# Phi's positive part as q plus max(-q, 0), added by GpSimd, in an attention and two-MLP kernel

## What was changed

ScalarE's `positive_q` is gone. GpSimd gets `phi_line`, which adds q to max(-q, 0), and so makes max(q, 0) in `phi`. It runs ahead of `round_vm` of the same pair, and for the first pair ahead of the loop. As ScalarE's exponential overwrites `phi_exp`, it now waits until `phi_line` has read it.

```diff
@@ GpSimd
+            def phi_line(p):
+                u = p % 2
+                pool.wait_ge(q_negated, p + 1)
+                if p >= 2:
+                    pool.wait_ge(turned[TAIL], p - 1)
+                q = nat[:, u, QT * P:2 * QT * P].rearrange("p (t c) -> p t c", t=QT)
+                pool.tensor_tensor(phi[:, u], q, phi_exp[:, :, :], ALU.add).then_inc(phi_line_done, 1)
...
             pool.tensor_scalar(qk[:, 0, 0:EDGE], qk[:, 0, 0:EDGE], -0.125, 1.0, ALU.mult, ALU.mult).then_inc(q_scaled, 1)
+            phi_line(0)
             for g in range(1, PAIRS + 2):
...
                 if is_pair(g - 2):
                     phi_by_z(g - 2)
+                if is_pair(g - 1) and g >= 2:
+                    phi_line(g - 1)
                 if is_pair(g - 1):
                     round_vm(g - 1)
@@ ScalarE
-            def positive_q(p):
-                u = p % 2
-                if p >= 2:
-                    act.wait_ge(turned[TAIL], p - 1)
-                q = nat[:, u, QT * P:2 * QT * P].rearrange("p (t c) -> p t c", t=QT)
-                act.activation(phi[:, u], q, ACT.Relu).then_inc(phi_line_done, 1)
-
             def exp_q(p):
-                act.wait_ge(q_negated, p + 1)
+                act.wait_ge(phi_line_done, p + 1)
                 act.activation(phi_exp[:, :, :], phi_exp[:, :, :], ACT.Exp, scale=-1.0).then_inc(phi_exp_done, 1)
...
             negative_q(0)
-            positive_q(0)
             exp_q(0)
...
-                if is_pair(g - 2) and g > 2:
-                    positive_q(g - 2)
                 if is_pair(g - 2) and g > 2:
                     exp_q(g - 2)
```

## The computation

```python
def phi(x):
    return np.where(x > 0, x, np.exp(x) - 1.0) + 1.0

# q, k, v: (4, 8, 576, 64); M_prev: (4, 8, 64, 64); z_prev: (4, 8, 64)
scores = scale * np.matmul(q, k.transpose(0, 1, 3, 2))     # causal mask, softmax over keys -> a
local = np.matmul(a, v)
q_p = phi(q)
mem_ret = np.einsum('bhsd,bhde->bhse', q_p, M_prev)
mem_norm = np.einsum('bhsd,bhd->bhs', q_p, z_prev)[..., None] + 1e-06
g = 1.0 / (1.0 + np.exp(-beta))[None, :, None, None]
attn = g * mem_ret / mem_norm + (1 - g) * local

x = attn in rows of 512                                    # 2304 tokens
h = x @ w_in;   x = elu(h) @ w_out                         # 512 -> 2048 -> 512
h = x @ w_in2;  out = (h * clip(h + 3, 0, 6) / 6) @ w_out2
```

## Baseline

| | us |
|---|---|
| median of 3 runs | 1027.25 (1025.92 to 1027.73) |
| the profiled execution, its own time | 1028.52 |
| its span in the trace | 1026.7 |
| busy in the span: TensorE | 1010.9 (98%) |
| VectorE | 630.0 (61%) |
| ScalarE | 320.1 (31%) |
| GpSimd | 173.6 (17%) |
| busy from 140 to 160 us (20 us of attention): TensorE | 19.58 |
| ScalarE | 18.98 |
| VectorE | 17.12 |
| GpSimd | 14.89 |

### One profiled run, no edit

How to read it: one execution, slowest core, us unless ns; L and a number is a source line. 1 busy time by engine, 2 the same in 40 slices (tenths; PEclk the granted TensorE clock), 3 DMA queues, 4 the chain that set the end, 5 groups by cost and what they waited for, 6 DMA issues and landing times.

```text
span 1026.7 us, 13936 instructions
## 1 busy us (share of the span) xinstructions
PE 1010.9 (98%) x5184; PEld 818.8 (80%) x5184; DVE 630.0 (61%) x1170; ACT 320.1 (31%) x744; POOL 173.6 (17%) x255
## 2 busy tenths in 40 slices
PE   6999999999999999999999999999999999999998
PEld 3776666678888888888998888888888888888897
DVE  4888888888664344434455566755655655555565
ACT  5999999985222101201212223001000100100000
POOL 6577878770000000000000000000000000000000
PEclk8999999999999999999999999999999999999999
DMA  5344344312330000000000232000000100100010
GB/s 185 125 155 134 130 144 154 115 44 74 103 103 1 1 1 1 0 0 0 1 1 1 63 102 82 21 1 25 17 0 0 41 0 0 41 0 0 0 42 21
DMA packets 22162, 49.50 MB, mean 48 GB/s; under 512 B 5200, under 2 KB 5344, under 8 KB 22112
## 3 DMA queue, kind: packets, MB, share of 16 engines
q1 hardware_dynamic: 21968, 48.84, 14.4%
q10 hardware_dynamic: 144, 0.00, 0.0%
HBM read 44.04 MB, written 4.79 MB: 48 GB/s over the span
## 4 chain that ended last, share of the span: by engine, by line
PE 85%; ACT 7%; DVE 5%; POOL 1%; issue 1%; DMA 0%; POOLq 0%; DVEq 0%; ACTq 0%
PE ps L601 38%; PE ps L615 19%; PE ps L623 19%; ACT prob L748 3%; PE ps L486 2%; DVE x_all L1054 2%; PE ps L525 1%; PE ps L557 1%; ACT x_low L754 1%; PE ps L531 1%; DVE pt_lo L1021 1%; DVE neg_max L1007 1%; ACT phi_exp L796 1%; PE ps L489 1%; DVE x_all L1061 1%
## 5 line engine op out<-in xcount | busy, mean ns | idle before, releaser
L601 PE MATMUL ps<-x_hi,w 128*128 128x512 f32 (+1 forms) x1280 | 362.7, 368 | 0.0
L601 PEld LDWEIGHTS ps<-x_hi,w 128*128 128x128 f32 x1280 | 232.8, 188 | 40.8
L601 PE MATMUL ps<-x_lo,w 128*128 128x512 f32 (+1 forms) x640 | 235.4, 368 | 0.0
L615 PE MATMUL ps<-h_hi,w 128*128 128x512 f32 (+1 forms) x640 | 181.2, 368 | 0.0
L623 PE MATMUL ps<-w,h_hi 128*128 128x512 f32 x576 | 177.7, 390 | 0.0
L601 PEld LDWEIGHTS ps<-x_lo,w 128*128 128x128 f32 x640 | 120.7, 189 | 20.1
L615 PEld LDWEIGHTS ps<-h_hi,w 128*128 128x128 f32 x640 | 116.1, 189 | 19.9
L1098 DVE CAST h_hi<-act_tmp 128x512 fp32r<-128x512 f32 (+1 forms) x160 | 64.0, 400 | 110.5 <-PE ps L615 58.6
L843 ACT ACTIVATE act_tmp<-ps 128x512 f32<-128x512 f32 (+1 forms) x80 | 44.4, 556 | 276.8 <-PE ps L601 276.8
L623 PEld LDWEIGHTS ps<-w,h_hi 128*128 128x128 f32 x576 | 107.2, 188 | 21.5
L615 PE MATMUL ps<-h_lo,w 128*128 128x512 f32 (+1 forms) x320 | 117.7, 368 | 0.0
(11 more groups left out here) (122 smaller groups left out, 1152.8 us busy)
## 6 DMA issues: line engine op xcount, KB each, us to landing
nat<-nat_in SPq DMA_DIRECT2D x16, 768.0 KB, 4.4
qk<-qk_t SPq DMA_DIRECT2D x15, 608.0 KB, 4.4
stage<-w_in SPq DMA_DIRECT2D x32, 256.0 KB, 2.7
stage<-w_out SPq DMA_DIRECT2D x32, 256.0 KB, 3.0
out<-rows_out SPq DMA_DIRECT2D x18, 256.0 KB, 2.1
r_rows<-r_dram SPq DMA_DIRECT2D x32, 128.0 KB, 2.7
r_rows<-r_dram SPq DMA_DIRECT2D x32, 16.0 KB, 2.6
qk<-qk_t SPq DMA_DIRECT2D x1, 352.0 KB, 5.0
```

The source lines that it names most:

```text
L601: mm = pe.matmul(ps[:, bank:bank + width], w[:, n, wp, 0, cols], xp[:, m, 0:width], start=(m == 0 and part == 0), stop=(m == KM - 1 and pa ...
L615: mm = pe.matmul(ps[:, Y_AT + 512 * m:Y_AT + 512 * m + width], w[:, n, wp, 1, cols], hp[:, n % 2, 0:width], start=(n == 0 and part == 0), ...
```

## Expected

The attention stage was taken as bound by a loop over TensorE, one ScalarE copy and VectorE, without ScalarE's positive part. Pairs 1 to 15 add 0 us, the first pair +1.0 us: 1027.25 + 1.0 = 1028.2 us, range 1026.5 to 1029.6 us.

## Timing with the edit

Run time stayed within half a per cent, up by 0.2%.

The changed kernel takes 1029.18 us (median of 10 runs, 1027.38 to 1029.96), against 1027.10 us for the kernel before (10 runs, 1025.76 to 1027.73). The ratio is 1.002, with a 95% interval from 1.0011 to 1.0028: 2.1 us slower, between 1.1 and 2.9 us.

What follows compares the result with a forecast made beforehand.

Steps and rivals of the forecast that it cites:

- ScalarE's relief is worth nothing: Pairs 1 to 15: rounding may come 0.64 us sooner, yet nothing starts sooner, as VectorE's own sums bind; expected 0 us.
- The first pair's round trip costs 1.0 us: First pair: GpSimd's 1.57 us plus about 0.05 us handing over replaces ScalarE's 0.62 us on the chain; +1.0 us, once.
- GpSimd's addition costs nothing in pairs 1 to 15: Steady pairs: the 1.57 us addition fits GpSimd's 2.52 us idle gap, ending 0.9 us before the value products; expected 0 us.
- The gap would be larger in stretches without GpSimd's weight work: Later pairs: GpSimd's idle gap, 2.52 us in the steady pair read, is larger where it has no weight work.

## Review

### Why the prediction was right in direction and half the size

The forecast was 1028.2 us, 0.95 us above the 1027.25 us known then; 1029.18 us were measured, 2.1 us above the 1027.10 us of the kernel before. The ratio, 1.002, lies on the edge between "within 0.2%", which had a chance of 0.77, and "slower by over 0.2%", which had 0.10. The main cause of the slower time is the first pair: with ScalarE's positive part replaced by GpSimd's addition in pair 0 alone, the kernel took 1028.95 us against 1027.28 us, which is 1.7 us of the 2.1 us (interval 0.9 to 2.9 us). With the replacement in pairs 1 to 15 alone it took 1027.76 us, 0.5 us more, which the measurement can't tell from nothing (ratio 0.9994 to 1.0013).

- **ScalarE's relief is worth nothing: right.** The argument was that ScalarE's rounding of the turned probabilities, which comes 0.64 us sooner, is taken up by VectorE only when its own sums are done. With the positive part of pairs 2 to 15 left out on both engines the kernel took 1027.56 us, and its periods, the time per pair, stayed 13.55 and 14.07 us. Most of the freed time came back as ScalarE waiting 0.45 us for the next row maximum, there and in the changed kernel. An engine that is 95% busy in a stage (18.98 of 20 us) was still not what held the stage back at that spot.
- **The first pair's round trip costs 1.0 us: right in mechanism, and nearly right in the trace.** ScalarE waits for GpSimd's addition, and the softmax exponentials of the next rows stand behind that wait. From the end of max(-q, 0) to the start of phi's exponential it took 1.64 us in the changed kernel (1.62 predicted), against 0.62 us for the positive part before. Counted from ScalarE's first exponential, ScalarE's copy of pair 0's output sums (`x_low`, once per pair) came 1.09 us later in the changed kernel and 1.0 us later with pair 0 alone changed. One part was left out: GpSimd itself is later too. With the exponential of pair 0 moved behind two softmax exponentials the copy came back by 0.74 us only, as max(-q, 0) of pair 1 then waited 0.66 us for GpSimd's final sum.
- **But the first pair cost 1.7 us in the timed runs: missed.** The prediction took the start for a sum of durations. TensorE's granted clock falls from 2.4 to 1.2 GHz between 13 and 16 us in every trace, at the end of TensorE's wait of 1.3 to 2.7 us for ScalarE's softmax exponentials or up to 1.5 us later, and stays there for about 10.3 or 6.8 us. In two traces with the same program up to there, one with each length, the copy of pair 0 comes 1.5 us apart (23.63 and 22.14 us behind ScalarE's first exponential). The long stretch's mean clock, 0.995, was found in 6 of 10 executions of the changed kernel and in none of 31 of the kernel before, where only the profiled execution had it. The changed kernel's six such runs have a median of 1029.4 us, 0.9 us above that profiled execution (1028.5 us); its other four have 1028.2 us, 0.9 to 1.1 us above the medians of the kernel before (1027.3 and 1027.1 us). With pair 0 alone changed the six runs with 0.995 have 1029.2 us and the other four 1028.1 us. So about 1 us, half of the 2.1 us, is left when executions of like clock are compared, and the other half goes with the more frequent long stretch. That the longer wait of TensorE (2.56 us for row exponentials, 1.85 us before) makes the long stretch more frequent is not shown: with the exponential of pair 0 moved behind two row exponentials TensorE's wait there is 1.73 us, and still 4 of 10 executions had 0.995. Which activity decides it stays open. The Trainium skill, TensorE: Matmul & The Clock Gate, Part 1, says that the same kernel shows a different number of slow matmuls from run to run. By that rule the start differs between executions of one program, and the traces of one and the same start agree, with 10.3 and 6.8 us.
- **GpSimd's addition costs nothing in pairs 1 to 15: this step failed, by 0.3 us.** It was argued from a gap of 2.52 us in GpSimd's own work in one steady pair, and the question asked was whether GpSimd would be late. From the third pair on it had room in every pair; the least was 0.47 us, at 173 us, where its gap before was 2.00 us. What it did was to hold up VectorE. In the period from 172.8 us VectorE's small add into the row sums (`den`, 20 columns), with both inputs in SBUF, took 0.48 us in place of 0.18 us and ended with GpSimd's addition; the period grew from 13.80 to 14.12 us. Changing pairs 1 to 15 alone kept it (0.48 us, 14.07 us), and changing pair 0 alone removed it (0.18 us, 13.81 us). The Trainium skill, SBUF — State Buffer, section "SBUF: two separate sides", says that a VectorE operation with two SBUF inputs and a GpSimd operation that reads SBUF take one shared port pair by an exclusive lock, and the later one is blocked for the whole instruction. The trace agrees: the add ended at 173.45 us and GpSimd's at 173.42 us. Of the changed kernel's 16 adds three were longer (0.45, 0.37 and 0.48 us). The 0.37 us one lengthened its period by 0.02 us at most; the 0.45 us one is pair 0's, which other work of GpSimd lengthens in every trace, by how much for the time no run shows.
- **The gap would be larger in stretches without GpSimd's weight work: true, and of no use.** The gap before was 3.2 to 3.8 us there. GpSimd's addition first waits for the transposed tail of the pair that used the buffer, and starts at 45.90 or 59.46 us in place of right behind the z product. GpSimd was still idle for 1.28 us before the value products let it go on.

### What to carry to other kernels

Before work moves to an idle engine, look at the first and last iteration apart from the steady ones: a step that is hidden in the loop can be the chain itself in the pipeline's start, and there a round trip to a slower engine costs its full difference (1.0 to 1.1 us of trace time here). Treat a gap on GpSimd as free only if no VectorE operation with two SBUF inputs falls into it with its end on the path. And when one trace of each version shows less than the timed runs do, compare the granted clock over many executions before looking for more waits.

### What the runs showed of the hardware that was not expected

A VectorE add of 20 columns took 0.48 us in place of 0.18 us when GpSimd's addition of two SBUF tiles was under way, and ended within 0.04 us of it, in all three kernels in which GpSimd makes the positive part of the later pairs. The same add in pair 0 took from 0.21 us to 0.86 us over six traces; the 0.86 us one ended 0.03 us behind a GpSimd subtraction that was there before the change too. In the trace of the changed kernel VectorE's two sums of a PSUM and an SBUF tile kept their 1.25 us while a GpSimd subtraction of SBUF tiles (0.45 us, from 174.82 us) ran beside them. TensorE's half-clock stretch at the start has two lengths, 10.3 and 6.8 us, in traces whose programs are the same up to that point.
